# Attention and two MLP layers on one core: two small constant tiles moved to the end of SBUF

## The chip, the cores and the metric

The kernel runs on one core of a Trainium2 chip. The metric is the device time of one execution in microseconds (us), the median of several runs. The profile is of one further execution.

## The reference

Bucketed attention on 16 heads, then two MLP layers on its output, all in float32:

```python
q_bucket, k_bucket = bits of (q @ proj > 0), bits of (k @ proj > 0)
scores = where(q_bucket == k_bucket, q @ k.T / 8, -1e9)
attn = exp(scores - max) / (sum + 1e-9)
x = (attn @ v) as [1536, 512]
h = x @ w_in1;  x = (h * tanh(softplus(h))) @ w_out1
h = x @ w_in2;  out = (P(h) / (Q(h) + 1e-6)) @ w_out2      # P cubic, Q quadratic in |h|
```

The model width is 512, the hidden width 2048, and there are 1536 tokens.

## The kernel before

Every engine has its own hand-written program, and the engines meet only at semaphores. There is no scheduler: what stands in a `block.` function is issued in that order.

**The attention part** (0 to about 228 us) goes through 8 pairs of heads. Its TensorE work is bit sums (line 429), scores (line 457), transposes of the probabilities (line 472) and the product with v (line 492).

**The MLP part** (about 229 us to the end) goes through 2 layers of 3 chunks of 512 tokens, and in each chunk through 16 slices `f` of 128 hidden units: 96 steps. Every float32 operand is split into a high and a low part of type float32r, and each product is made of three matmuls of 128 x 128 weights (the stationary operand) on 512 columns (the moving operand). In one step TensorE issues two groups of twelve matmuls:

- `hidden` (lines 564 to 566): w_in slice f times the chunk's tokens. The stationary operand is a slice of the weight tile of `f`, the moving one lies in `x_hi` or `x_lo`.
- `output` (lines 591 to 593 in layer one, 599 to 601 in layer two), four steps behind (`LAG = 4`): w_out slice f and the activated hidden tile. In layer one a slice of the weights is stationary and a slot of `g_hi` or `g_lo` moves; in layer two a slice of `g_hi` or `g_lo` is stationary and the weights move.

```python
for k in range(KT):
    whi = w_tile(f, 0)[:, k * P:(k + 1) * P]
    wlo = w_tile(f, 1)[:, k * P:(k + 1) * P]
    hi, lo = tokens(x_hi, c, k), tokens(x_lo, c, k)
    mm(z, whi, hi, start=k == 0, stop=False)
    mm(z, whi, lo, start=False, stop=False)
    x = mm(z, wlo, hi, start=False, stop=k == KT - 1)
```

The profile writes `bank<-x_hi,w_a` for such a matmul, without saying which operand moves. Weight tiles are kept in SBUF for a whole layer: `w_tile` takes `w_a` for f below 6 (`WRES = 6`) and `w_b` for f from 6 to 15.

Between `hidden` and `output` of a tile, ScalarE, VectorE and GpSimd work out the activation in `t_e`, `t_u`, `t_g`, `t_d`; ScalarE writes `g_hi` (line 752) and GpSimd `g_lo` (line 1105). TensorE's `output` waits for that `g_lo` (semaphore `gl_ok`). TensorE's `hidden` of tile n waits until the bank of tile n - 3 is read: in layer two by VectorE's line 935 (semaphore `th_ok`). After the last slice of a chunk ScalarE reads the four sums of the chunk (`read_sums`), which must wait for TensorE. While a layer's weights are split, ScalarE, VectorE and GpSimd have an instruction more for each slice in some steps.

**Where the tiles lie.** SBUF tensors are laid one behind the other in the order of the program, each start rounded up to 32 bytes within a partition; the first one of the kernel starts at byte 1152. `x_hi`, `x_lo`, `w_raw`, `y_f` and `w_a` come first; each of them is a multiple of 2048 bytes long. Then came `ab` (32 bytes) and `cst` (16 bytes, rounded up to 32), which hold the coefficients of layer two and some constants that ScalarE adds as a bias. Behind them are two regions that share the same bytes: the tiles of the attention part (stack `att`, closed before the next opens) and those of the MLP part (stack `mlp`). The engines' programs use a region's tiles in turn.

| tile | start before | start after | before, mod 2048 | after, mod 2048 |
|---|---|---|---|---|
| x_hi | 1152 | 1152 | 1152 | 1152 |
| w_a | 66688 | 66688 | 1152 | 1152 |
| ab, cst | 115840, 115872 | 229216, 229248 | | |
| q_raw (first of att) | 115904 | 115840 | 1216 | 1152 |
| tab (of att) | 223424 | 223360 | 192 | 128 |
| pjm (of att) | 223968 | 223904 | 736 | 672 |
| g_hi | 130240 | 130176 | 1216 | 1152 |
| w_b | 146624 | 146560 | 1216 | 1152 |

The slices that a matmul takes start at multiples of 512 bytes from their tile's start.

Of the kernel before, what the change touches and what calls it, by code (L numbers as in the profile page):

```python
# [26 lines left out]
F32, F32R, BF16 = mybir.dt.float32, mybir.dt.float32r, mybir.dt.bfloat16  # L27
# [4 lines left out]
P = 128  # L32
# [21 lines left out]
OT = HALF // P  # L54
AWAY = 3
XL = 2
SETUP = 7
DIST = 128
PARTS_ACT, PARTS_DVE, PARTS_POOL = 4, 1, 5
# [16 lines left out]
def build(nc, q, k, v, proj, w_in1, w_out1, w_in2, w_out2, coef_a, coef_b, table, out):  # L76
# [5 lines left out]
    with ctx:  # L82
# [3 lines left out]
        def sb(name, shape, dt, where=ctx):  # L86
            return where.enter_context(nc.sbuf_tensor(name, shape, dt))

        def ps(name, shape, where):
            return where.enter_context(nc.psum_tensor(name, [P, *shape], F32))  # L90
# [7 lines left out]
        y_a = y_f[:].rearrange("p m t -> p (m t)")[:, 0:4 * HALF].rearrange("p (o k) -> p o k", o=4)  # L98
        pj = y_f[:, KT - 1, 0:2 * P].rearrange("p (n m) -> p n m", n=2)
        ones = y_f[:, 0, 0:(P + HALF) // 2].bitcast(BF16)  # L100
        ab = sb("ab", [P, 8], F32)
        cst = sb("cst", [P, 4], F32)


        att = ExitStack()
# [24 lines left out]
        mlp = ctx.enter_context(ExitStack())  # L130
# [5 lines left out]
        g_hi = sb("g_hi", [P, 4, TOK], F32R, mlp)  # L136
        g_lo = sb("g_lo", [P, 4, TOK], F32R, mlp)
        w_b = sb("w_b", [P, FT - WRES, 4, 512], F32R, mlp)
        bank = [ps(f"bank{i}", [512], mlp) for i in range(8)]
        acc = bank[3:7]  # L140
        inverse = bank[2]
# [135 lines left out]
        def opening(c):  # L277
            return isinstance(c, int) and c == 0
# [9 lines left out]
        def apart(eng, true_sem, true_value, sem, value):  # L288

            if not isinstance(value, int):
                value = eng.to_reg(value)
                eng.wait_ge(true_sem, true_value)
            eng.wait_ge(sem, value)
# [7 lines left out]
        def w_slot(w):  # L303

            if not isinstance(w, int) or w <= WRES:
                return 0, w + 1
            return w % 2, (w - WRES) // 2 + 1 + (WRES if w % 2 == 0 else 0)
# [109 lines left out]
        def _(pe):  # L417
# [80 lines left out]
            def warm_up(count):  # L498
                for m in range(count):
                    mm(ps_o[:, 0:HALF], ones[:, 0:P], ones[:, P:P + HALF], start=True, stop=True)  # L500

            def prologue():
                pe.wait_ge(warm_ok, 1)
                warm_up(WARM[0])
                pe.wait_ge(c_dve, SETUP)
                for n in range(2):
# [33 lines left out]
            def hidden(layer, c, f):  # L540
# [5 lines left out]
                if layer == 0 and f == 0 and c < 2:  # L546
                    pe.wait_ge(xl_ok, XL + (PAIRS if opening(c) else 2 * PAIRS))
                    if opening(c):
# [74 lines left out]
        def _(act):  # L623
# [130 lines left out]
            def split_w(w):  # L754
# [3 lines left out]
                if w == WRES:  # L758
                    act.wait_ge(pv_ok, 2 * HEADS)
                    act.wait_ge(xl_ok, XL + 2 * PAIRS)  # L760
                slot, nth = w_slot(w)
# [198 lines left out]
        def _(pool):  # L960
            tt, ts = nc.gpsimd.tensor_tensor, nc.gpsimd.tensor_scalar

            def wait(sem, value):
                apart(pool, c_dve, SETUP, sem, value)

# [61 lines left out]
            def prologue():  # L1027
                pool.sem_inc(xl_ok, XL)
                nc.gpsimd.memset(qa[D:P, :, :].bitcast(F32), 0.0).then_inc(z_ok, 1)
                nc.gpsimd.memset(ka[D:P, :, :].bitcast(F32), 0.0).then_inc(z_ok, 1)  # L1030
                for n, (dst, src, sent, value) in enumerate(((qa[0:D, 0, :], q_hi, qk_hi, 1), (qb[D:P, 0, :], q_lo, qk_lo, 1),
                                                             (kb[D:P, 0, :], k_hi, qk_hi, 2))):
                    pool.wait_ge(sent, value)
                    if n:
                        pool.wait_ge(part_pool, n)
                    ts(dst, src[0:D, :].bitcast(F32), 1.0, 1.0, ALU.mult, ALU.mult).then_inc(part_pool, 1)
                pool.wait_ge(z_ok, 2)
                for half in range(2):
                    pool.wait_ge(r_ok, half + 1)
                    pool.wait_ge(part_pool, 3 + half)  # L1040
                    ts(ka[D:D + ROWS, 0, half_cols[half]], code[32:32 + ROWS, half_cols[half]].bitcast(F32), -BIG, 1.0,
                       ALU.mult, ALU.mult).then_inc(part_pool, 1)
                pool.wait_ge(part_act, PARTS_ACT)
                pool.wait_ge(part_dve, PARTS_DVE)
                pool.wait_ge(part_pool, PARTS_POOL)
                scale_code(0)
                split_v(0, 0)
# [112 lines left out]
```

## Time and profile before

| | |
|---|---|
| median of 3 runs | 774.28 us (772.95 to 774.55) |
| profiled execution | 773.0 us, span of its instructions 771.2 us |
| granted TensorE clock | 1.00 of full speed, mean over the span |
| TensorE busy (matmuls) | 763.5 us, 99% |
| VectorE, ScalarE, GpSimd busy | 674.2, 578.1, 597.7 us |

The busy share of TensorE says that matmuls are in flight nearly all the time. It doesn't say how fast they follow each other: they overlap, and a duration in the profile (some 0.39 us for 512 columns) is longer than the distance from one start to the next. That distance is read from the timeline.

### The profile page before, as it was taken

To read this page: it belongs to the slowest core of one execution; us is meant where nothing else is said; L and a number is where in the kernel's file an instruction comes from. 1 tells how busy PE (TensorE), PEld (TensorE's weight loads), DVE (VectorE), ACT (ScalarE), POOL (GpSimd) and SP (SyncE) were. 2 spreads that over 40 slices of the span, in tenths; PEclk is the share of its full clock that TensorE was granted. 3 is DMA by queue.
4 is the path that set the end of the run, shared out by engine and by line. 5 is a ranking of instruction groups with operands and counts; after the bars stand their busy time and mean duration, and the time that the engine had idled before them with its cause. 6 is when DMAs were issued, how large, how long until landed. Compare 5 with 4: busy or idle time off the path is not lost.

```text
span 771.2 us, 11615 instructions
## 1 busy us (share of the span) xinstructions
PE 763.5 (99%) x3816; PEld 649.1 (84%) x3816; DVE 674.2 (87%) x749; ACT 578.1 (75%) x1051; POOL 597.7 (77%) x506
## 2 busy tenths in 40 slices
PE   8999999999999999999999999999999999999998
PEld 5999999999998788888888888888888888888886
DVE  6899899898986999989887889979999898859984
ACT  6888888888885677776655767778878886758774
POOL 6678798789735999879776899869988687648864
PEclk9999999999999999999999999999999999999999
DMA  7655764855600233000000013201200100010001
GB/s 204 157 113 145 178 153 111 192 154 117 152 32 2 68 96 96 15 0 1 1 0 1 1 55 83 83 28 57 81 0 1 55 1 0 1 55 1 2 1 54
DMA packets 35243, 49.11 MB, mean 64 GB/s; under 512 B 3720, under 2 KB 20360, under 8 KB 35184
## 3 DMA queue, kind: packets, MB, share of 16 engines
q1 hardware_dynamic: 35184, 48.38, 23.8%
q8 instruction: 31, 0.51, 0.3%
q14 instruction: 28, 0.23, 0.1%
HBM read 26.42 MB, written 3.15 MB: 38 GB/s over the span
## 4 chain that ended last, share of the span: by engine, by line
PE 66%; POOL 2%; issue 0%; ACT 0%; POOLq 0%
PE bank L565 11%; PE bank L566 11%; PE bank L564 11%; PE bank L599 6%; PE bank L600 6%; PE bank L601 6%; PE bank L591 6%; PE bank L592 5%; PE bank L593 5%; POOL t_g L1088 1%; POOL t_u L1083 0%; POOL x_lo L1024 0%; POOL g_lo L1105 0%; POOL w_b L1123 0%; ACT t_u L713 0%
## 5 line engine op out<-in xcount | busy, mean ns | idle before, releaser
L1105 POOL TENSOR_TENSOR g_lo<-t_g,g_hi 128x512 fp32r<-128x512 f32 x96 | 125.2, 1304 | 66.0 <-ACT g_hi L752 66.0
L927 DVE RECIPROCAL bank<-t_d 128x512 f32<-128x512 f32 x48 | 160.9, 3352 | 13.7 <-ACT t_d L726 13.5
L938 DVE RECIPROCAL bank<-t_e 128x512 f32<-128x512 f32 x48 | 160.8, 3351 | 1.5 <-POOL t_e L1097 1.5
L833 DVE TENSOR_SCALAR_CACHE_REDUCE prob<-ps_s 128x768 f32<-128x768 f32 x96 | 90.9, 948 | 9.2 <-PE ps_s L457 6.7
L565 PE MATMUL bank<-x_lo,w_b 128*128 128x512 f32 x240 | 94.7, 395 | 0.0
L566 PE MATMUL bank<-x_hi,w_b 128*128 128x512 f32 x240 | 94.7, 395 | 0.0
L564 PE MATMUL bank<-x_hi,w_b 128*128 128x512 f32 x240 | 94.7, 394 | 0.0
L844 DVE TENSOR_TENSOR pt_lo<-ps_t,pt_hi 128x384 fp32r<-128x384 f32 x160 | 81.7, 552 | 13.6 <-ACT pt_hi L649 13.0
L631 ACT ACTIVATE prob<-prob,nmax 128x768 f32<-128x768 f32 x96 | 89.8, 936 | 2.7 <-DVE prob L833 2.3
L649 ACT ACTIVATE pt_hi<-ps_t 128x384 fp32r<-128x384 f32 x160 | 69.6, 487 | 27.1 <-PE ps_t L472 26.6
L472 PE MATMUL ps_t<-tab,prob 128*128 128x128 f32 x576 | 81.0, 276 | 1.1 <-DVE pt_lo L844 0.9
L726 ACT ACTIVATE t_d<-t_u,cst 128x512 f32<-128x512 f32 x48 | 34.8, 724 | 60.4 <-POOL t_u L1083 38.4
L752 ACT ACTIVATE g_hi<-t_g 128x512 fp32r<-128x512 f32 x96 | 59.9, 624 | 26.7 <-DVE t_g L941 24.8
L1083 POOL TENSOR_TENSOR t_u<-t_u,t_e 128x512 f32<-128x512 f32 x48 | 63.1, 1314 | 17.1 <-ACT t_u L713 16.4
L472 PEld LDWEIGHTS ps_t<-tab,prob 128*128 128x128 f32 x576 | 66.1, 140 | 10.4 <-issue 5.0
L1097 POOL TENSOR_TENSOR t_e<-t_d,t_e 128x512 f32<-128x512 f32 x48 | 63.4, 1320 | 13.8 <-ACT t_d L740 13.8
L1088 POOL TENSOR_TENSOR t_g<-t_g,t_u 128x512 f32<-128x512 f32 x48 | 66.5, 1386 | 6.6
L457 PE MATMUL ps_s<-kb,qb 128*128 128x384 f32 x192 | 67.3, 351 | 0.7 <-DVE prob L833 0.4
L457 PE MATMUL ps_s<-ka,qa 128*128 128x384 f32 x192 | 64.5, 336 | 0.0
L1100 POOL TENSOR_TENSOR t_g<-t_g,t_u 128x512 f32<-128x512 f32 x48 | 62.2, 1296 | 0.0
L935 DVE TENSOR_TENSOR t_g<-bank,t_g 128x512 f32<-128x512 f32 x48 | 32.9, 686 | 28.4 <-ACT t_u L745 28.4
L564 PE MATMUL bank<-x_hi,w_a 128*128 128x512 f32 x144 | 56.3, 391 | 0.0
(135 smaller groups left out, 2086.0 us busy)
## 6 DMA issues: line engine op xcount, KB each, us to landing
w_raw<-moe_w_in_dram SPq DMA_DIRECT2D x32, 256.0 KB, 2.7
w_raw<-moe_w_out_dram SPq DMA_DIRECT2D x32, 256.0 KB, 2.7
q_raw<-q_dram SPq DMA_DIRECT2D x8, 384.0 KB, 4.3
k_raw<-k_dram SPq DMA_DIRECT2D x8, 384.0 KB, 4.9
v_raw<-v_dram SPq DMA_DIRECT2D x8, 384.0 KB, 5.0
out_dram<-w_raw SPq DMA_DIRECT2D x12, 256.0 KB, 2.2
qb<-q_hi SPq DMA_DIRECT2D x15, 192.0 KB
qa<-q_hi SPq DMA_DIRECT2D x15, 192.0 KB
```

What stands on the lines that cost most here:

```text
L457: z = mm(ps_s[:, t % 2, o, 0:HALF], x[:, s, t * P:(t + 1) * P], y[:, s, half_cols[o]], start=m == 0, stop=m == 1)
L472: z = tr(ps_t[:, o, kt * P:(kt + 1) * P], prob[:, t % 3, (o * OT + kt) * P:(o * OT + kt + 1) * P], ident)
L564: mm(z, whi, hi, start=k == 0, stop=False)
L565: mm(z, whi, lo, start=False, stop=False)
L566: x = mm(z, wlo, hi, start=False, stop=k == KT - 1)
L631: fn(prob[:, t % 3, :], prob[:, t % 3, :], ACT.Exp, bias=nmax[:, j:j + 1], scale=-1.0, accum_out=rsum[:, t, s:s + 1]).then_inc(ex_ok, 1)
L833: nc.vector.tensor_scalar(prob[:, t % 3, :].rearrange("p (o k) -> p o k", o=2), ps_s[:, t % 2, :, 0:HALF], MASKED, FAR, ALU.min, ALU.min, ...
L844: tt(of_tile(pt_lo, t, o), by_key(ps_t[:, o, 0:HALF]), of_tile(pt_hi, t, o).bitcast(F32), ALU.subtract).then_inc(ptl_ok, 1)
L927: nc.vector.reciprocal(inverse[:, :], t_d[:]).then_inc(rc_ok, 1)
L938: nc.vector.reciprocal(inverse[:, :], t_e[:, j, :]).then_inc(rc_ok, 1)
L1088: tt(t_g[:, j, :], t_g[:, j, :], t_u[:, j, :], ALU.mult).then_inc(hu_ok, 1)
L1105: tt(g_lo[:, f % 4, :], t_g[:, f % 2, :], g_hi[:, f % 4, :].bitcast(F32), ALU.subtract).then_inc(gl_ok, 1)
```

## The change

`ab` and `cst` are no longer allocated between `w_a` and the two regions, but at the end of the MLP region, behind a pad `gap` of 184 words (736 bytes). The pad takes them past the end of the attention region (its last tile, `rwide`, ends at byte 229216 of the new layout), since `ab` and `cst` are written while attention still runs. All tiles of both regions thereby start 64 bytes lower. Nothing else changes: each engine has the same instructions in the same order, and only addresses differ.

```diff
+GAP = 184
...
-        ab = sb("ab", [P, 8], F32)
-        cst = sb("cst", [P, 4], F32)
...
         w_b = sb("w_b", [P, FT - WRES, 4, 512], F32R, mlp)
+        sb("gap", [P, GAP], F32, mlp)
+        ab = sb("ab", [P, 8], F32, mlp)
+        cst = sb("cst", [P, 4], F32, mlp)
```

## Rows read from the trace of the kernel before

**Rows 1.** The page: busy time, and the granted TensorE clock in 40 slices.
```profile
PE 763.5 (99%) x3816; PEld 649.1 (84%) x3816; DVE 674.2 (87%) x749; ACT 578.1 (75%) x1051; POOL 597.7 (77%) x506
...
PEclk9999999999999999999999999999999999999999
```

**Rows 2.** Groups of matmuls from 225 us on: tiles, count, busy us, mean ns.
```profile
L565 PE MATMUL bank<-x_lo,w_b 128*128 128x512 f32 x240 | 94.7, 395 | 0.0
...
L565 PE MATMUL bank<-x_lo,w_a 128*128 128x512 f32 x144 | 56.2, 390 | 0.0
...
L600 PE MATMUL bank<-w_a,g_hi 128*128 128x512 f32 x72 | 28.5, 396 | 0.0
...
L600 PE MATMUL bank<-w_b,g_hi 128*128 128x512 f32 x120 | 46.9, 390 | 0.0
```

**Rows 3.** Timeline (start us, us, what), TensorE, first matmuls of three successive groups.
```profile
357.88 0.39 PE L564 MATMUL bank<-x_hi,w_b 128*128 128x512 f32 x1
...
360.68 0.40 PE L591 MATMUL bank<-g_hi,w_a 128*128 128x512 f32 x1
...
363.48 0.39 PE L564 MATMUL bank<-x_hi,w_b 128*128 128x512 f32 x1
```

**Rows 4.** The timeline, TensorE, first matmuls of three other successive groups.
```profile
313.72 0.39 PE L564 MATMUL bank<-x_hi,w_a 128*128 128x512 f32 x1
...
316.45 0.39 PE L591 MATMUL bank<-g_hi,w_b 128*128 128x512 f32 x1
...
319.21 0.39 PE L564 MATMUL bank<-x_hi,w_a 128*128 128x512 f32 x1
```

**Rows 5.** The timeline, TensorE, where groups of one kind follow each other.
```profile
243.97 0.39 PE L564 MATMUL bank<-x_hi,w_a 128*128 128x512 f32 x1
...
246.69 0.39 PE L564 MATMUL bank<-x_hi,w_a 128*128 128x512 f32 x1
...
759.70 0.39 PE L599 MATMUL bank<-w_b,g_hi 128*128 128x512 f32 x1
...
762.42 0.39 PE L599 MATMUL bank<-w_b,g_hi 128*128 128x512 f32 x1
```

**Rows 6.** The timeline, TensorE, bit sums of the attention part, 384 columns.
```profile
103.75 0.34 PE L429 MATMUL ps_r<-q_hi,pjm 128*128 128x384 f32 x1
...
104.10 0.34 PE L429 MATMUL ps_r<-q_hi,pjm 128*128 128x384 f32 x1
```

**Rows 7.** The timeline, TensorE, start and end of the unbroken stretch.
```profile
260.90 0.50 PE L591 MATMUL bank<-g_hi,w_a 128*128 128x512 f32 x1 [0.23 <-POOL g_lo L1105]
261.24 0.39 PE L592 MATMUL bank<-g_lo,w_a 128*128 128x512 f32 x1
...
767.63 0.39 PE L601 MATMUL bank<-w_b,g_lo 128*128 128x512 f32 x1
```

**Rows 8.** The timeline, GpSimd, line 1105 for tiles 2 and 11, layer one.
```profile
259.56 1.29 POOL L1105 TENSOR_TENSOR g_lo<-t_g,g_hi 128x512 fp32r<-128x512 f32 x1
...
308.74 1.29 POOL L1105 TENSOR_TENSOR g_lo<-t_g,g_hi 128x512 fp32r<-128x512 f32 x1
```

**Rows 9.** Timeline, VectorE line 935 (layer two, tiles 2 and 12), and TensorE.
```profile
515.19 0.69 DVE L935 TENSOR_TENSOR t_g<-bank,t_g 128x512 f32<-128x512 f32 x1 [3.96 <-ACT t_u L745]
...
572.54 0.68 DVE L935 TENSOR_TENSOR t_g<-bank,t_g 128x512 f32<-128x512 f32 x1
...
512.81 0.39 PE L564 MATMUL bank<-x_hi,w_a 128*128 128x512 f32 x1
...
518.34 0.39 PE L564 MATMUL bank<-x_hi,w_a 128*128 128x512 f32 x1
```

**Rows 10.** Instructions that touch one tile: GpSimd's low halves of weights.
```profile
L1074 POOL TENSOR_TENSOR w_a<-w_raw,w_a x12: 1287/1295/1300, 58.7 to 207.5; 128x512 fp32r<-128x512 f32 x12
...
L1123 POOL TENSOR_TENSOR w_b<-w_raw,w_b x20: 1285/1296/1312, 255.3 to 569.5; 128x512 fp32r<-128x512 f32 x20
```

**Rows 11.** The timeline, ScalarE, the wait for the first load.
```profile
4.56 0.84 ACT L670 ACTIVATE q_hi<-q_raw 128x768 fp32r<-128x768 f32 x1 [2.34 <-DMA q_raw<-q_dram]
```

## The prediction

> **What bounds the kernel now.** I began with the busy shares: TensorE has matmuls in flight for 99% of the span, at the full granted clock in every slice [rows 1]. No other engine is above 87%. The next question is whether TensorE runs without pause, and at what pace. The timeline answers both. The last pause is at 260.90 us, where `output` of tile 2 waited for GpSimd's `g_lo`; from 261.24 us on the matmuls follow each other without a gap to the last start at 767.63 us [rows 7]. So before 260.90 us the end is set by a chain through ScalarE and GpSimd as well, and a faster TensorE gains nothing there. Behind it, every nanosecond between two matmul starts counts. The kernel is now bound by the start-to-start distance of its 512-column matmuls.
>
> That distance is not the same for all, although shape, type and clock are. A group of twelve takes 2.80 us where `x` moves over weights from `w_b`, and 2.80 us where a `g` slot moves over `w_a` [rows 3]: 233.3 ns each. It takes 2.73 us for `x` with `w_a`, and 2.76 us for `g` with `w_b` behind it [rows 4]. Where groups of one kind follow each other, `x` with `w_a` as well as `g` with `w_b`, it takes 2.72 us, 226.7 ns each [rows 5]. The modelled durations sort in the same way: 395 and 396 ns for the slow pairings, 390 and 390 ns for the fast ones [rows 2].
>
> Put beside the table of addresses, the pattern is this. `x` and `w_a` start at the same remainder, 1152 mod 2048; `g` and `w_b` share another, 1216. A pair of operands with equal remainders is fast, and a pair that differs by 64 bytes is slow, whichever of the two is stationary. The 64 bytes are `ab` and `cst`.
>
> Two other readings of the pattern fail. Distance: `w_a` to `g_hi` is 14 to 72 KB and slow, `g_hi` to `w_b` is 8 to 98 KB and fast. A border in SBUF between the two groups would explain the pairs too. It would have to lie between the end of `w_a` and the start of `g_hi`, and I know no row that puts one there, but none that excludes it either. This is the first rival.
>
> **The change, part by part.**
>
> *The pace of the MLP matmuls.* After the change all four tiles have the remainder 1152. The slices start at multiples of 512 bytes from there, and `x` with `w_a` already runs through all such differences and is fast in all. From 261.24 to 767.63 us there are 2194 intervals (11 left of the group that waited, 88 steps of 24, 12 of the last `hidden`, 5 groups of `output` at the end, less one): 506.39 us, a mean of 230.8 ns [rows 7]. At 226.7 ns they take 497.3 us. That is 9.1 us less.
>
> I take 226.7 rather than the 2.73 and 2.76 us of [rows 4] for this reason. In [rows 4] both pairings are fast, yet a step takes 5.49 us, not twice 2.72 = 5.44. The two groups differ there in the remainder of what they read (1152, then 1216). Among groups of one kind nothing is added, although each has its semaphore waits too [rows 5]. So I read the 0.05 us as the price of going from one remainder to the other, and it goes with the difference. The other end is that it stays (second rival).
>
> *Waits that come up.* A faster TensorE catches up with the others in two places.
> In layer one, GpSimd ends `g_lo` of tile 2 at 259.56 + 1.29 = 260.85 us and of tile 11 at 308.74 + 1.29 = 310.03 us [rows 8]: 49.18 us for nine steps, which VectorE and GpSimd set themselves. TensorE would reach tile 11 after 215 more intervals from 261.24 us, at 309.97 us. The handover took 0.05 us for tile 2 (260.85 to 260.90 us), so it starts at 310.08: 0.1 us lost.
> In layer two, VectorE's line 935 frees the banks for `hidden`. Tile 2 ends at 515.88 us, tile 12 at 573.22 us, 57.34 us for ten steps; TensorE asks for the first at 518.34 us, 2.46 us later [rows 9]. Both are anchored at the end of layer one's last output (512.81 us), since ScalarE reads the sums then; the step from there to 518.34 shrinks from 5.53 to 5.44, which leaves 2.37 us. Ten steps of TensorE take 54.4 us, so it arrives 57.34 - 54.4 - 2.37 = 0.57 us too early, with the handover 0.6 us lost. If part of VectorE's stretch was itself waiting for TensorE, less is lost: bounds 0 and 0.6, and I take 0.6, the cautious end.
> Later VectorE takes less than TensorE for a step, and the lost time isn't added to.
>
> *The attention part.* All its matmul operands lie in one region and move together, so their differences stay. Bit sums, whose `pjm` differs from `q_hi` by 32 bytes mod 64, take 0.35 us for two matmuls of 384 columns [rows 6], 175 ns, which leaves no room for a slow kind. Cost nil, between 0 and some 0.1 us either way.
>
> *Other engines.* GpSimd's subtraction takes 1295 ns into `w_a` and 1296 ns into `w_b` [rows 10], which start at different remainders. So its work doesn't feel 64 bytes; ScalarE and VectorE I take to be the same. `ab` and `cst` are read as one number per partition, as before, from another place: nil.
>
> *Loads.* The tiles of `q`, `k` and `v` start 64 bytes lower. The load that TensorE's first product hangs on is the first one, waited for by ScalarE for 2.34 us [rows 11]. No row has a load to another remainder of the same shape; a change of a tenth of that wait would be 0.2 us either way. I take 0.
>
> Sum: -9.1 + 0.1 + 0.6 = -8.4 us. Against the profiled execution (773.0 us, of which 771.2 are span) that gives 764.6. The median is 1.3 us above that execution, so the forecast of the median is 774.28 - 8.4 = 765.9 us.
>
> **The rivals.**
>
> *Nothing changes* (8%). The slow pairs are slow for another reason, a border between the regions or something that goes with the step. Then 774.3 us. For it: the pairing follows the two regions exactly. Against: the fine differences inside one pairing, such as the added 0.05 us, look like phases.
> The Trainium skill speaks for this rival. Its page "SBUF — State Buffer", in Specifications (TRN2), gives lines of 16 bytes as what an engine's access has to respect, and in "A bandwidth-pool intuition that's wrong" a second, independent read port for weight loads. All starts are multiples of 16 bytes before and after, so by these two the pace would be one and the same for all pairs and the change worth nothing. The trace disagrees on the first part: 233.3 against 226.7 ns [rows 3, 5].
>
> *The step keeps its 0.05 us* (20%). If the addition belongs to the alternation of `hidden` and `output` as such, every step takes 5.49 us as in [rows 4]. Then 88 x 5.49 = 483.1, with 82 intervals at 226.7 ns = 18.6, makes 501.7 us: 4.7 us less, and no waits come up (5.49 is above GpSimd's 49.18 / 9 = 5.46). 769.6 us. Against it stands that groups with the same waits but no change of remainder don't pay.
>
> *Equal remainders collide* (4%). With everything at one phase, the weight load of the next matmul and the moving stream might meet in the same bytes mod 2048 in pairs that I haven't seen, above all `x` with `w_b`. `w_b` starts at an odd multiple of 2048 from `w_a`. If that made all matmuls slow, 2194 intervals at 233.3 ns are 511.9 us, 5.5 us more: 779.8 us. It decides against the change as soon as more than some 1370 of the 2194 are slow (9.1 us / 6.6 ns). Against it: `x` with `w_a` has all these differences already, and is fast.
>
> *The change doesn't do what it says.* The tiles start at 1152 and not at 0 mod 2048. If a true multiple of 2048 were what matters, `x` with `w_a` could not be fast now. It falls in with "nothing changes".
>
> **How the numbers follow.** Forecast 66%, the step's addition stays 20%, nothing changes 8%, collision 4%, something unforeseen on the slow side 2%. About 0.2% (1.5 us) is what a measurement of this kernel can tell from no change; its three runs lie 1.6 us apart. Faster by more: 0.87, within: 0.08, slower: 0.05. The low end is the full 9.1 us, no waits, and a median as near the profiled execution as the best run of before: 772.95 - 9.1 = 763.9. The high end takes in the second rival with 0.6 us of spread: 770.2.
>
> **What would show it.** In the changed profile groups of `x` with `w_b` and `g` with `w_a` should take 2.72 us, and steps 5.44 us nearly everywhere. TensorE should wait for `g_lo` once or more before tile 11 and for VectorE's line 935 about tiles 9 to 12 of layer two, 0.7 us together. The attention part up to 228 us should be the same to a tenth. The forecast is wrong in its main step if groups of `x` with `w_b` still take 2.80 us, and in its second if they take 2.73 with 2.76 us behind them.

## The result, and the profile after

| | before | after |
|---|---|---|
| median | 773.91 us (772.95 to 774.55, 4 runs) | 765.01 us (764.32 to 765.79, 4 runs) |
| profiled execution, span | 771.2 us | 762.7 us |

The ratio is 0.9888, 95% interval 0.9876 to 0.9900: 8.9 us less, 1.1%. A second measurement, again of 4 runs, gave 764.86 us and 0.9887 (0.9867 to 0.9906). The forecast was 765.9 us.

The page of the changed kernel, its span and its busy time:

```profile
span 762.7 us, 11615 instructions
...
PE 755.2 (99%) x3816; PEld 648.1 (85%) x3816; DVE 673.7 (88%) x749; ACT 578.1 (76%) x1051; POOL 597.4 (78%) x506
```

The share of TensorE is 99% as before [rows 1], in a span 8.5 us shorter. The share would never have shown what the change does. The line numbers are now higher by 2: `hidden` is at 566 to 568, `output` at 593 to 595 and 601 to 603.

The groups of matmuls from 225 us on, by shape (busy us, mean ns of one), beside [rows 2]:

```profile
L567 PE MATMUL bank<-x_lo,w_b 128*128 128x512 f32 x240 | 93.4, 389 | 0.0
...
L567 PE MATMUL bank<-x_lo,w_a 128*128 128x512 f32 x144 | 56.0, 389 | 0.0
...
L602 PE MATMUL bank<-w_a,g_hi 128*128 128x512 f32 x72 | 28.0, 389 | 0.0
...
L602 PE MATMUL bank<-w_b,g_hi 128*128 128x512 f32 x120 | 46.7, 389 | 0.0
```

All four pairings have one duration now, 389 ns, where two of them had 395 and 396. The timeline says the same in distances. The first matmuls of two sets of successive groups, the first with the slow pairings of [rows 3], the second with the fast ones of [rows 4]:

```profile
356.05 0.39 PE L566 MATMUL bank<-x_hi,w_b 128*128 128x512 f32 x1
...
358.77 0.39 PE L593 MATMUL bank<-g_hi,w_a 128*128 128x512 f32 x1
...
361.49 0.39 PE L566 MATMUL bank<-x_hi,w_b 128*128 128x512 f32 x1
...
405.01 0.39 PE L566 MATMUL bank<-x_hi,w_a 128*128 128x512 f32 x1
...
407.73 0.39 PE L593 MATMUL bank<-g_hi,w_b 128*128 128x512 f32 x1
...
410.45 0.39 PE L566 MATMUL bank<-x_hi,w_a 128*128 128x512 f32 x1
```

Every group shown takes 2.72 us. The 0.05 us that a step paid in [rows 4] is gone too. The unbroken stretch, beside [rows 7]:

```profile
260.48 0.50 PE L593 MATMUL bank<-g_hi,w_a 128*128 128x512 f32 x1 [0.39 <-POOL g_lo L1107]
...
260.82 0.39 PE L594 MATMUL bank<-g_lo,w_a 128*128 128x512 f32 x1
...
759.16 0.39 PE L603 MATMUL bank<-w_b,g_lo 128*128 128x512 f32 x1
```

From 260.82 to 759.16 us it is 498.34 us for the same 2194 intervals, against 506.39: 8.05 us less. At 226.7 ns throughout it would be 497.3. So TensorE lost 1.0 us to waits, in the two stretches that the prediction named. In layer one, GpSimd's line that ends `g_lo` of tiles 2 and 11, and TensorE's `output` of tile 11:

```profile
259.14 1.29 POOL L1107 TENSOR_TENSOR g_lo<-t_g,g_hi 128x512 fp32r<-128x512 f32 x1
...
308.33 1.30 POOL L1107 TENSOR_TENSOR g_lo<-t_g,g_hi 128x512 fp32r<-128x512 f32 x1
...
309.79 0.40 PE L593 MATMUL bank<-g_hi,w_b 128*128 128x512 f32 x1
```

GpSimd takes 308.33 + 1.30 - (259.14 + 1.29) = 49.20 us for the nine steps, as before [rows 8]. TensorE could have been at tile 11 after 215 intervals, at 309.55 us, and starts at 309.79: 0.24 us lost. It isn't lost at tile 11: from tile 3 to tile 11 every `output` starts 0.15 to 0.20 us after its `g_lo` is ready, so TensorE goes at GpSimd's pace and loses a little in each step. In layer two, VectorE's line for tiles 8 and 12, and TensorE:

```profile
546.21 0.68 DVE L937 TENSOR_TENSOR t_g<-bank,t_g 128x512 f32<-128x512 f32 x1
...
568.05 0.68 DVE L937 TENSOR_TENSOR t_g<-bank,t_g 128x512 f32<-128x512 f32 x1
...
513.81 0.39 PE L566 MATMUL bank<-x_hi,w_a 128*128 128x512 f32 x1
...
547.03 0.47 PE L566 MATMUL bank<-x_hi,w_b 128*128 128x512 f32 x1 [0.42 <-DVE t_g L937]
...
568.97 0.40 PE L566 MATMUL bank<-x_hi,w_b 128*128 128x512 f32 x1
```

At 547.03 us the profile shows the wait by name: the `hidden` of tile 11, which needs tile 8, ready at 546.89 us. Six steps from 513.81 us would have put it at 546.45, so 0.58 us are lost there. Tile 12 is ready at 568.73 us, and the `hidden` that needs it starts at 568.97. Ten steps from 513.81 would have ended at 568.21: 0.76 us lost in all, of which 0.18 came after tile 8. The 0.24 of layer one and the 0.76 are the missing 1.0 us.

The rest of the shorter span, 0.4 us, came about before the stretch, which starts at 260.82 and not at 261.24 us. The last experiment looks at where it comes from.

### The profile page after: what moved, and what is told of

The parts are those of the page before. It is cut to its first block, busy times and chain, and to the rows that moved or that the text cites. A ratio compares the mean times of both kernels' runs of the same rounds, so it can differ in the third digit from the quotient of the medians.

```text
span 762.7 us, 11615 instructions
## 1 busy us (share of the span) xinstructions
PE 755.2 (99%) x3816; PEld 648.1 (85%) x3816; DVE 673.7 (88%) x749; ACT 578.1 (76%) x1051; POOL 597.4 (78%) x506
## 4 chain that ended last, share of the span: by engine, by line
PE 60%; POOL 4%; DVE 2%; issue 1%; ACT 1%; POOLq 0%
PE bank L566 10%; PE bank L567 10%; PE bank L568 10%; PE bank L593 6%; PE bank L594 5%; PE bank L595 5%; PE bank L601 5%; PE bank L603 5%; PE bank L602 5%; DVE bank L940 1%; POOL g_lo L1107 1%; POOL t_e L1099 1%; POOL t_g L1090 1%; POOL t_u L1085 0%; POOL t_g L1102 0%
## 5 line engine op out<-in xcount | busy, mean ns | idle before, releaser
L566 PE MATMUL bank<-x_hi,w_b 128*128 128x512 f32 x240 | 93.5, 390 | 0.4 <-DVE t_g L937 0.4
L568 PE MATMUL bank<-x_hi,w_b 128*128 128x512 f32 x240 | 93.4, 389 | 0.0
L566 PE MATMUL bank<-x_hi,w_a 128*128 128x512 f32 x144 | 56.2, 390 | 0.0
L568 PE MATMUL bank<-x_hi,w_a 128*128 128x512 f32 x144 | 56.0, 389 | 0.0
```

## The experiments

Most of them leave the attention part as it is in the changed kernel, and differ in where the large tiles of the MLP part stand. The measure that tells them apart is the length of the unbroken stretch, from the second matmul of `output` of tile 2 to the last matmul, because it leaves out how the first loads fell. The last columns are the means of the start-to-start distances of `hidden` (x) and `output` (g), those under 260 ns, from the timeline.

| kernel | w_b off x and g by | time us | stretch us | x, w_b ns | g, w_b ns, layer 1 and 2 |
|---|---|---|---|---|---|
| before | 64 off x, 0 off g | 773.91 | 506.39 | 233.3 | 229.0, 228.8 |
| changed | 0 | 765.01 | 498.34 | 226.8 | 227.1, 226.7 |
| wb4 | 4 | 775.27 | 508.64 | 232.2 | 232.1, 238.2 |
| wb16 | 16 | 767.87 | 501.50 | 228.1 | 227.9, 231.5 |
| wb32 | 32 | 774.07 | 507.71 | 233.1 | 233.1, 233.2 |
| wb64 | 64 | 774.46 | 507.76 | 233.2 | 233.3, 231.5 |
| wb128 | 128 | 774.15 | 507.53 | 232.7 | 232.7, 232.7 |
| wb256 | 256 | 766.51 | 498.38 | 226.8 | 227.0, 226.7 |
| wb512 | 512 | 764.26 | 498.38 | 226.9 | 227.0, 226.7 |
| ab_first_wa | 64 off x, 0 off g | 773.52 | 506.22 | 233.3 | 228.3, 228.1 |
| ab_first_x | 0 | 765.15 | 498.42 | 226.8 | 227.0, 226.7 |

Of the experiments, only ab_first_x and the repeated changed kernel were timed in several runs; the others are one execution each, whose time is good to some 0.3% (7 runs of the kernel before, timed beside the last of them, lie between 772.66 and 775.13 us). The stretches of the four fast layouts agree within 0.1 us.

**One tile moved by itself.** wb32, wb64, wb128, wb256 and wb512 put a pad ahead of `w_b` in the changed kernel and take as much from the pad at the end (wb64 here):

```diff
+        sb("shift", [P, 16], F32, mlp)
         w_b = sb("w_b", [P, FT - WRES, 4, 512], F32R, mlp)
-        sb("gap", [P, GAP], F32, mlp)
+        sb("gap", [P, GAP - 16], F32, mlp)
```

wb64: 

> The changed kernel with a pad of 64 bytes ahead of w_b alone (taken from the pad at the end), so that w_b differs by 64 bytes from x and from g, while x, w_a and g keep one remainder. Theory A (the difference of the two operands' remainders sets the pace): every group on w_b takes 2.80 us, x as well as g, and every group on w_a 2.72 us but for a few hundredths where the remainder changes; some 1380 matmuls behind 260 us at +6.7 ns are +9.2 us, less the 0.8 us of waits that go: about 773 us. Rival B (the old layout was slow because all tiles behind w_a lay off the first ones, that is, where a tile lies against the start of SBUF, not against its partner): g on w_b would stay as fast as in the kernel before.

The three first matmuls of successive groups, `hidden` and `output` both on `w_b`:

```profile
380.56 0.40 PE L567 MATMUL bank<-x_hi,w_b 128*128 128x512 f32 x1
...
383.36 0.40 PE L594 MATMUL bank<-g_hi,w_b 128*128 128x512 f32 x1
...
386.15 0.40 PE L567 MATMUL bank<-x_hi,w_b 128*128 128x512 f32 x1
```

Both groups take 2.80 us. In the kernel before `g` on `w_b` took 2.76 [rows 4]; `w_b` has gone back to a remainder of 1216, as it had there, but `g` hasn't. So it is the partner that counts. Theory A held, rival B fell. One size was off: in layer two, where `w_b` moves and `g` is stationary, `output` took 2.78 us in the mean (231.5 ns) and not 2.80.

wb128: 

> The same with 128 bytes ahead of w_b. Theory A1 (only the difference mod 128 bytes counts): all groups 2.72 us, 765 us. Theory A2 (any difference mod 512 or 2048 counts): groups on w_b 2.80 us or another slow value, 773 us or so. I hold A1 for likelier, 60 to 40, since the slow kind costs 16 columns, which are 64 bytes, and not more.

```profile
380.36 0.40 PE L567 MATMUL bank<-x_hi,w_b 128*128 128x512 f32 x1
...
383.15 0.39 PE L594 MATMUL bank<-g_hi,w_b 128*128 128x512 f32 x1
...
385.94 0.39 PE L567 MATMUL bank<-x_hi,w_b 128*128 128x512 f32 x1
```

2.79 us each: my likelier case, that only the difference mod 128 counts, was wrong.

wb256: 

> 256 bytes ahead of w_b. 128 bytes were as slow as 64, so the difference doesn't count mod 128. Theory A256 (it counts mod 256): 2.72 us, 765 us. Theory A512 (it counts mod 512 or more): groups on w_b near 2.79 us, 772 to 774 us. 30 to 70.

```profile
379.73 0.39 PE L567 MATMUL bank<-x_hi,w_b 128*128 128x512 f32 x1
...
382.45 0.39 PE L594 MATMUL bank<-g_hi,w_b 128*128 128x512 f32 x1
...
385.17 0.39 PE L567 MATMUL bank<-x_hi,w_b 128*128 128x512 f32 x1
```

2.72 us each. Here too the less likely case came out: the difference counts mod 256. wb512 confirms it.

wb512: 

> 512 bytes ahead of w_b. The slices of 128 columns already put all multiples of 512 bytes between the two operands, at no cost. So if the phase theory holds, all groups take 2.72 us and the kernel 765 us, whatever the period is up to 512. If it is the pad itself, or w_b's place against 2048, that costs: 2.80 us on w_b and 773 us.

It ran in 764.26 us with a stretch of 498.38, so a pad as such costs nothing, and a start at a multiple of 2048 bytes is more than is needed.

wb32: 

> The same with 32 bytes ahead of w_b. In the attention part a pair that differs by 32 bytes was fast at 384 columns. If the pace goes by blocks of 64 bytes, groups on w_b take 2.72 us, 765 us. If it goes by the exact difference, they take between 2.72 and 2.80 us, and the time lies between 765 and 773 us, at 769 if the cost is in proportion.

Its groups on `w_b` are as slow as with 64 bytes, 233 ns. The pace doesn't go by blocks of 64 bytes, and not in proportion.

For wb16 and wb4 the tile is a view into a larger one:

```diff
-        w_b = sb("w_b", [P, FT - WRES, 4, 512], F32R, mlp)
-        sb("gap", [P, GAP], F32, mlp)
+        w_b_room = sb("w_b_room", [P, 4 + (FT - WRES) * 4 * 512], F32R, mlp)
+        w_b = w_b_room[:, 4:].rearrange("p (f r c) -> p f r c", f=FT - WRES, r=4)
+        sb("gap", [P, GAP - 8], F32, mlp)
```

This is the edit of wb16; in wb4 the view starts one word in instead of four.

wb16: 

> The same with 16 bytes ahead of w_b (a view that starts four words into its tile). Blocks of 64 bytes: 2.72 us and 765 us. In proportion to the difference: 2.74 us and 767 us. Blocks of 16 bytes, any difference slow: 2.80 us and 773 us.

The stretch is 3.2 us longer than in the changed kernel. The cost lies above all in layer two's `output`, 231.5 ns, where `w_b` is the moving operand; as the stationary one, 16 bytes off, it costs some 1 ns. The mean durations of matmuls of layer one's `output`, then of layer two's, say the same:

```profile
L595 PE MATMUL bank<-g_lo,w_b_room 128*128 128x512 f32 x120 | 46.8, 390 | 0.0
...
L603 PE MATMUL bank<-w_b_room,g_hi 128*128 128x512 f32 x120 | 47.3, 394 | 0.0
```

The kernel's time fits the value expected in proportion (767 us), and so do the groups of layer one, some 2.74 us; layer two's `output`, 2.78 us, fits none of the three.

wb4: 

> 4 bytes ahead of w_b (a view that starts one word into its tile). 16 bytes cost a part of the matmuls their pace, 32 all of those on w_b. If the cost grows with the difference, 4 bytes cost less than 16: under 767 us. If an operand that isn't at a multiple of 16 bytes costs by itself, groups on w_b take 2.80 us or more and the kernel 773 us or more.

It is the slowest of all, so the cost doesn't simply grow with the difference. A group of layer two's `output`, from its first matmul to the next `hidden`:

```profile
660.93 0.40 PE L602 MATMUL bank<-w_b_room,g_hi 128*128 128x512 f32 x1
...
663.79 0.40 PE L567 MATMUL bank<-x_hi,w_b_room 128*128 128x512 f32 x1
```

2.86 us, above the 2.80 of the layouts at multiples of 16 bytes. As the stationary operand `w_b` costs less, 232.2 ns. Here the tile is off a multiple of 16 bytes and 4 bytes off its partners at once; no run has all tiles 4 bytes off together, so which of the two costs is argued and not shown.

**Both sides of the old border.** Both start from the kernel before. ab_first_wa puts `ab` and `cst` ahead of `w_a`, ab_first_x ahead of `x_hi`. The new lines of ab_first_wa:

```diff
+        ab = sb("ab", [P, 8], F32)
+        cst = sb("cst", [P, 4], F32)
         w_a = sb("w_a", [P, WRES, 4, 512], F32R)
```

ab_first_wa: 

> ab and cst (64 bytes) ahead of w_a: x keeps its place, w_a, g and w_b all lie 64 bytes further. Theory A: hidden (x against w_a and w_b) slow throughout, 2.80 us, output (g against w_a and w_b) fast but for the change of phase, about 2.74 us; a step 5.54 us, so 88 steps 487.5 and 774 us. Border rival (pairs of x or w_a with tiles behind them are slow): the pattern of the kernel before, output on w_a 2.76 to 2.80 us and hidden on w_a 2.73 us.

`hidden` on `w_a`, the pairing that was fast in the kernel before, then `output` on `w_b`:

```profile
408.48 0.39 PE L565 MATMUL bank<-x_hi,w_a 128*128 128x512 f32 x1
...
411.28 0.39 PE L592 MATMUL bank<-g_hi,w_b 128*128 128x512 f32 x1
...
414.02 0.39 PE L565 MATMUL bank<-x_hi,w_a 128*128 128x512 f32 x1
```

`x` against `w_a` now takes 2.80 us, and every `output` 2.74, on `w_a` as well (means of 228.3 ns). Two tiles that lie on one side of the old border are slow, and a pair across it is fast. The addition of some 0.02 us a group is there again where the remainder changes from group to group.

ab_first_x: 

> ab and cst ahead of x_hi: every large tile lies 64 bytes further and all keep one remainder, which is 1216 and not 1152 mod 2048. Theory A (only the difference counts): 2.72 us everywhere, 765 us, ratio to the kernel before 0.989. Rival (tiles must start at one given multiple, of 128 bytes or more): some or all groups 2.80 us, 773 us or more, ratio 1.00 or above.

765.15 us, ratio 0.9894 (0.9876 to 0.9911), stretch 498.42. The tiles that meet in the MLP part all start at 1216 mod 2048 and are as fast as at 1152. 1152 is a multiple of 128 bytes and 1216 is not, so no such multiple has to be met; the tiles have to agree.

**The attention part.** scores64 puts the same pad of 64 bytes between `qa, qb` and `ka, kb` (the pad at the end grows by as much).

scores64: 

> The changed kernel with 64 bytes between qa, qb and ka, kb of the attention part, so that the two operands of every score matmul (384 of them, 384 columns) differ by 64 bytes; the probabilities' tiles move along with ka, kb and keep their differences, and pjm then differs from q_hi by 96. MLP as in the changed kernel. If a difference costs each matmul the same 6.7 ns as at 512 columns: score matmuls start 180 ns apart and not 173, at most 2.6 us on the attention part where nothing hides it. If 384 columns don't feel it, as the bit sums at 32 bytes suggested: 173 to 174 ns, attention the same, 765 us. The two at 50 to 50.

Every second score matmul, then the first bit sum:

```profile
103.01 0.34 PE L461 MATMUL ps_s<-kb,qb 128*128 128x384 f32 x1
...
103.36 0.34 PE L461 MATMUL ps_s<-kb,qb 128*128 128x384 f32 x1
...
103.70 0.34 PE L433 MATMUL ps_r<-q_hi,pjm 128*128 128x384 f32 x1
```

0.35 us for two, 173 to 174 ns in the median, as in the changed kernel. The second of my two cases holds for the scores: there 64 bytes cost nothing that can be seen. The same pad puts `pjm` 96 bytes off `q_hi` instead of 32, and the bit sums do feel that. Their mean durations here, then in the changed kernel, between 60 and 228 us:

```profile
L433 PE MATMUL ps_r<-q_hi,pjm 128*128 128x384 f32 x20 | 6.8, 338 | 0.0
```

```profile
L431 PE MATMUL ps_r<-q_hi,pjm 128*128 128x384 f32 x20 | 6.7, 336 | 0.0
```

Successive bit sums start 176 ns apart in the mean here, and 174 in the changed kernel (over 63 or 64 distances). So 384 columns are not free of the effect; it is smaller there, and the kernel's time doesn't show it.

att_aligned moves `tab` and the small tiles behind `rwide`, so that `pjm` and `rwide` agree with the rest:

```diff
+        pjm = sb("pjm", [P, 4, P], F32R, att)
+        rwide = sb("rwide", [P, QT, P], F32, att)
         tab = sb("tab", [P, P + 2], F32, att)
-        pjm = sb("pjm", [P, 4, P], F32R, att)
...
-        rwide = sb("rwide", [P, QT, P], F32, att)
```

att_aligned: 

> The changed kernel with tab and the small tiles nmax, rsum, rinv moved to the end of the attention region, so that pjm and rwide, the last operands that lie 32 bytes off, have the same remainder as the rest. The bit sums already run at 173 to 175 ns a matmul, so I expect no change over 0.3 us: 765 us. If their 32 bytes cost something that their spacing doesn't show, up to 84 x 6.7 ns = 0.6 us are gained.

765.52 us; bit sums 174 ns apart in the mean, as in the changed kernel. Nothing is gained, as expected.

**The 0.4 us ahead of the stretch.**

after_again: 

> The changed kernel again, timed against the kernel before beside the others on the same chip: 765 us, ratio 0.989. Its first 230 us tell whether the 0.4 us that the first profile gained ahead of the MLP part belong to the change: if they do, the first matmul of hidden starts at 229.3 us again; if they are the first loads' spread, anywhere between 229.2 and 229.8.

The first `hidden` of the changed kernel, in its first profile, in its second, and in wb256, whose attention part has the same addresses:

```profile
229.28 0.40 PE L566 MATMUL bank<-x_hi,w_a 128*128 128x512 f32 x1
```

```profile
229.70 0.40 PE L566 MATMUL bank<-x_hi,w_a 128*128 128x512 f32 x1
```

```profile
231.17 0.40 PE L567 MATMUL bank<-x_hi,w_a 128*128 128x512 f32 x1
```

229.28, 229.70 and 231.17 us; over the nine profiles with these addresses it is 228.99 to 231.17. The kernel before had 229.73. So the 0.4 us lie well within what the same addresses give from one execution to the next, and nothing shows them to be the change's; the kernel before has one profile only.

## Why the prediction was right, point by point

- **What bounds.** The kernel's end was set by the start-to-start distance of the 512-column matmuls behind 260.9 us. The stretch gave 8.05 of the 8.5 us.
- **The pace.** Predicted 226.7 ns and 2.72 us for every group, on all pairings; measured the same. The cause, the difference between the remainders of the two operands, is shown by wb64, ab_first_wa and ab_first_x from three sides. The 2.80 us read for `g` over `w_a` in [rows 3] is one group; over layer one these matmuls start 231.1 ns apart in the mean, 2.77 us a group. The sum isn't touched by it, since it starts from the whole stretch. What the prediction left open was the period. It is 256 bytes (wb128 slow, wb256 and wb512 fast).
- **The addition of 0.05 us a step.** It went, as the forecast had it, and came back with a change of remainder in ab_first_wa. The second rival, that it belongs to the alternation as such, is out.
- **The waits.** The two stretches and their lengths were right: 49.20 us for 49.18, and 2.37 us ahead at the first tile of layer two as worked out. The place in layer two was not quite: the sum waits for tile 12, but most of the loss, 0.58 of 0.76 us, came at tile 8, which VectorE ends late within its ten steps (in the kernel before too: 35.47 us for the first six and 21.87 for the last four). The total is hardly changed by it. The term that was mis-sized is the handover. I took 0.05 us from the one wait that the kernel before shows. In the changed kernel TensorE, waiting or just arriving, starts 0.14 to 0.25 us after the tile is ready (0.16 at tile 11 of layer one, 0.14 and 0.24 at tiles 8 and 12 of layer two). So the waits cost 1.0 us and not 0.7.
- **Attention, other engines, loads.** Nil, and nil within what the runs show. The time ahead of the stretch differs between executions by more than the 0.2 us that I allowed for the loads. By luck that spread, 0.4 us in this pair, made up for the waits in the span: 8.5 us for 8.4.
- **The median.** The forecast took the median 1.3 us above the profiled execution; for the changed kernel it is 0.45 us above it. That, and not the trace, is most of the 0.9 us between 765.9 and 765.01.
- **The rivals.** *Nothing changes*, which the Trainium skill's page "SBUF — State Buffer" spoke for (lines of 16 bytes in Specifications (TRN2), and an own read port for weight loads in "A bandwidth-pool intuition that's wrong"), is out for these matmuls: multiples of 16 bytes are not enough. That row of the Trainium skill's page also states that each crossing to a new line pays a penalty; wb4's moving operand, off such a multiple and the slowest of all with 238.2 ns, agrees with it, though no run shows the lines to be the reason. *Equal remainders collide*: no pair did. *The change doesn't do what it says*: no tile starts at a multiple of 2048, and ab_first_x shows that none has to.

Why a difference costs up to 6.7 ns (16 cycles of the full 2.4 GHz) a matmul at 512 columns, and at 384 nothing at 64 bytes and some 2 ns at 96, stays open. The runs show the rule for these tiles, and not the mechanism.

## What to carry to other kernels

If TensorE is busy all the time, look at the distance between the starts of equal matmuls, sorted by the pair of tiles they read; a few per cent between pairs of the same shape point to the addresses. Keep tiles that meet in 512-column float32r matmuls at the same remainder mod 256 bytes, and put small tiles behind the large ones. When an edit makes the bounding engine faster by some nanoseconds per instruction, work out step by step where the next engine's pace is within a per cent of it, since that is where the gain is given back.

## What the runs showed of the hardware that I had not expected

- Float32r matmuls of 128x512 whose two operands differ by 32, 64 or 128 bytes mod 256 follow each other at 231.1 to 233.4 ns, and those whose operands agree at 226.7: 4 to 7 ns more. At 256 and 512 bytes nothing is left of it.
- It isn't symmetrical, and at 64 bytes the numbers go by which operand lies ahead, not by which one moves; no run was made for this, but it fits all that there are. With the moving operand 64 bytes ahead of the stationary one it is 231.1 ns (before, layer one, `g` over `w_a`) and 231.5 (wb64, layer two, `w_b` over `g`); with the moving one 64 bytes behind it is 233.3 (wb64, layer one, `g` over `w_b`) and 233.4 (before, layer two, `w_a` over `g`). At 128 bytes, where ahead and behind are the same mod 256, all three kinds take 232.7. The mean durations go the same way; layer one in the kernel before, then layer one and layer two in wb64 (layer two in the kernel before is in [rows 2]):

```profile
L592 PE MATMUL bank<-g_lo,w_a 128*128 128x512 f32 x72 | 28.3, 393 | 0.0
```

```profile
L595 PE MATMUL bank<-g_lo,w_b 128*128 128x512 f32 x120 | 47.5, 396 | 0.0
...
L603 PE MATMUL bank<-w_b,g_hi 128*128 128x512 f32 x120 | 47.3, 394 | 0.0
```

- At 16 bytes the moving operand ahead costs 5 ns (231.5) and behind some 1 ns (227.9, 228.1). There `w_b` moves in the one case and is stationary in the other, so the sign and the role aren't taken apart.
- At 384 columns the scores pay nothing for 64 bytes, with the moving operand ahead: 173 to 174 ns either way. The bit sums pay some 2 ns for 96 bytes, with the moving one behind.
- A group that follows one at another remainder takes some 0.01 to 0.04 us more, although its own operands agree (2.73 and 2.76 us in [rows 4] and 2.74 in ab_first_wa, for 2.72).
